# A group's scaling ahead of the next group's scores, and a new order of loads and gate rows in the first tile

**Profiler page.** How to read it: one execution, slowest core, us unless ns; L and a number is a source line. 1 busy time by engine, 2 the same in 40 slices (tenths; PEclk the granted TensorE clock), 3 DMA queues, 4 the chain that set the end, 5 groups by cost and what they waited for, 6 DMA issues and landing times.

```text
span 487.9 us, 8981 instructions
## 1 busy us (share of the span) xinstructions
PE 468.7 (96%) x3053; PEld 451.2 (92%) x3053; DVE 327.2 (67%) x640; ACT 215.1 (44%) x546; POOL 238.0 (49%) x255
## 2 busy tenths in 40 slices
PE   7998899989999999998999999998999999999996
PEld 5887899979999999998999999998999999988996
DVE  7585984958887554669888564578889532237563
ACT  2352455353645424155745424245655422245652
POOL 6431556726657225335657324245666422235673
PEclk9999999997999999999999999999999999999999
DMA  7867446172444593222454394214443310004563
GB/s 115 176 127 164 132 118 202 40 193 47 116 114 117 107 145 93 68 66 74 110 119 115 102 155 114 68 26 103 120 117 91 96 37 0 1 12 120 135 125 100
DMA packets 83129, 49.82 MB, mean 102 GB/s; under 512 B 43508, under 2 KB 81932, under 8 KB 83084
## 3 DMA queue, kind: packets, MB, share of 16 engines
q1 hardware_dynamic: 82940, 49.08, 42.4%
q10 hardware_dynamic: 144, 0.16, 0.1%
HBM read 47.23 MB, written 2.00 MB: 101 GB/s over the span
## 4 chain that ended last, share of the span: by engine, by line
PE 71%; DVE 14%; issue 6%; POOL 3%; ACT 3%; DMA 2%; SPq 0%; DVEq 0%; ACTq 0%; POOLq 0%
PE bank L1127 36%; PE bank L1140 15%; PE bank L1143 7%; PE bank L1086 4%; DVE u L866 2%; PE bank L1074 2%; DMA shared<-in_moe_w_out 2%; PE bank L1022 2%; DVE xr L820 2%; DVE xn L827 1%; DVE win L836 1%; PE bank L1081 1%; PE bank L1097 1%; POOL w L975 1%; PE bank L1179 1%
## 5 line engine op out<-in xcount | busy, mean ns | idle before, releaser
L983 POOL TENSOR_TENSOR hidT<-hid,hidT 128x384 fp32r<-128x384 f32 x112 | 117.7, 1051 | 196.8 <-ACT hidT L606 196.7
L606 ACT CAST hidT<-hid 128x384 fp32r<-128x384 f32 x112 | 57.4, 513 | 118.7 <-DVE hid L849 77.4
L1127 PE MATMUL bank<-x2T,win 128*128 128x384 f32 x512 | 102.1, 344 | 1.9 <-DVE win L836 1.1
L1127 PEld LDWEIGHTS bank<-x2T,win 128*128 128x128 f32 x512 | 90.0, 193 | 3.4 <-DVE win L836 2.1
L843 DVE SCALAR_TENSOR_TENSOR u<-th,bank 128x384 f32<-128x384 f32 x48 | 26.5, 552 | 75.9 <-ACT th L631 75.9
L1127 PE MATMUL bank<-xT,wg 128*128 128x384 f32 x384 | 75.3, 338 | 2.0 <-DVE u L843 2.0
L1127 PE MATMUL bank<-xT,wv 128*128 128x384 f32 x384 | 75.5, 339 | 0.6 <-DVE hid L849 0.6
L1127 PEld LDWEIGHTS bank<-xT,wg 128*128 128x128 f32 x384 | 65.6, 188 | 3.8 <-DVE u L843 2.3
L1127 PEld LDWEIGHTS bank<-xT,wv 128*128 128x128 f32 x384 | 66.7, 188 | 1.6 <-DVE hid L849 0.9
L1140 PE MATMUL bank<-w,hidT 128*128 128x320 f32 x360 | 63.6, 312 | 1.3 <-POOL w L975 1.2
L975 POOL TENSOR_TENSOR w<-shared,w 128x320 fp32r<-128x320 f32 x60 | 53.3, 888 | 14.2 <-ACT w L625 14.2
(11 more groups left out here) (138 smaller groups left out, 630.0 us busy)
## 6 DMA issues: line engine op xcount, KB each, us to landing
shared<-in_moe_w_out SPq DMA_DIRECT2D x38, 320.0 KB, 5.4
shared<-in_moe_w_in SPq DMA_DIRECT2D x34, 256.0 KB
dx<-m_rows SPq DMA_DIRECT2D x9, 512.0 KB, 4.1
shared<-in_moe_w_in SPq DMA_DIRECT2D x34, 128.0 KB
k_in<-in_k SPq DMA_DIRECT2D x12, 160.0 KB, 4.3
v_in<-in_v SPq DMA_DIRECT2D x12, 160.0 KB, 4.6
o_in<-in_o_gate SPq DMA_DIRECT2D x12, 160.0 KB, 4.4
shared<-in_moe_w_gate SPq DMA_DIRECT2D x6, 256.0 KB
```

The costliest lines, as they stand in the source:

```text
L606: a.copy(hidT[:, i % NH, 0], hid[:, i % 2]).then_inc(s_hid_hi, 1)
L983: gp.tensor_tensor(hidT[:, i % NH, 1], hid[:, i % 2], hidT[:, i % NH, 0].bitcast(F32), ALU.subtract).then_inc(s_hid_lo, 1)
L1127: last = te.matmul(dst, w[:, blk, col:col + P], x[:, part, xb, :], start=(n == 0), stop=(n == len(terms) - 1))
```

**Old kernel.**

| what | value |
|---|---|
| time, median of 3 runs (lowest, highest) | 489.53 us (487.44, 491.53) |
| the profiled execution: time, span | 489.75 us, 487.9 us |
| TensorE matmuls busy | 468.7 us (96%) |
| VectorE, ScalarE, GpSimd busy | 327.2 us (67%), 215.1 us (44%), 238.0 us (49%) |
| second layer's projections (L1127, x2T and win), 512 matmuls | 102.1 us busy |
| TensorE waits at L1179 (transposes of x2T), 4 times | 4.3 us in total, 2.1 us the longest |
| granted clock of TensorE over the span | 0.993 |

**Reference program.**

```python
for t in range(S):                                  # attention, per batch and head
    m_new = np.maximum(f_gate[:, :, t] + m, i_gate[:, :, t])
    f_stab = np.exp(f_gate[:, :, t] + m - m_new)
    i_stab = np.exp(i_gate[:, :, t] - m_new)
    m = m_new
    C = f_stab[:, :, None, None] * C + i_stab[:, :, None, None] * np.einsum('bhd,bhe->bhde', vt, kt)
    n = f_stab[:, :, None] * n + i_stab[:, :, None] * kt
    h_tilde = np.einsum('bhde,bhe->bhd', C, qt)
    denom = np.maximum(np.abs(np.einsum('bhd,bhd->bh', n, qt)[:, :, None]), 1.0)
    y[:, :, t] = sigmoid(o_gate[:, :, t]) * h_tilde / denom
...
xn = x / np.sqrt(np.mean(x * x, axis=-1, keepdims=True) + 1e-06) * rms_g   # first layer
g = xn @ w_gate
x = (g * (1.0 / (1.0 + np.exp(-g))) * (xn @ w_val)) @ w_out
...
h = x @ w_in                                        # second layer
out = (np.maximum(h, 0.0) + alpha * np.minimum(h, 0.0)) @ w_out2
```

**Modification.** In every tile the item `scale` of group g - 1 moves from behind the scores `S` of group g to in front of them. The prologue, built from the same list, keeps its order by two added lines. The first tile has marks of its own, by which the gate rows and the items up to the second group's stand later among the items of the first layer. On SyncE's queue the first loads of w_in no longer wait for the last piece of w_out, and the first load of the second layer's w_out now waits for it alone, and stands behind the q and k loads of group 2.

```diff
--- before.py
+++ after.py
@@ -60,8 +60,8 @@
 ATT = [("rows", n) for n in range(N_ROWS)] + [("gates", 0)]
 for _g in range(G):
 
-    ATT += [("qT", _g), ("kT", _g)] + [("norm", _g - 1)] * (_g > 0) + [("D0", _g), ("D1", _g), ("S", _g)]
-    ATT += [("scale", _g - 1)] * (_g > 0) + [("state", _g), ("inter", _g), ("intra", _g)] + [("norm", _g)] * (_g == G - 1)
+    ATT += [("qT", _g), ("kT", _g)] + [("norm", _g - 1)] * (_g > 0) + [("D0", _g), ("D1", _g)]
+    ATT += [("scale", _g - 1)] * (_g > 0) + [("S", _g), ("state", _g), ("inter", _g), ("intra", _g)] + [("norm", _g)] * (_g == G - 1)
 ATT += [("scale", G - 1)] + [("xT", g) for g in range(G)]
 MLP = [("gate", 0), ("val", 0)]
 for _j in range(1, J1):
@@ -75,13 +75,16 @@
 MARKS = [(0, 0), (2, 0), (10, 6), (14, 7), (34, 22), (35, 23), (37, 24), (38, 25), (57, 37), (58, 37), (68, 38), (69, 40), (71, 40)]
 
 
-def merged():
+FIRST_MARKS = [(0, 0), (6, 0), (11, 6), (15, 6), (16, 7)] + MARKS[4:]
+
+
+def merged(marks):
 
 
     out, k = [], 0
     for n, item in enumerate(MLP):
         out.append(("mlp", item))
-        (n0, k0), (n1, k1) = [pair for pair in zip(MARKS, MARKS[1:]) if pair[0][0] <= n + 1][-1]
+        (n0, k0), (n1, k1) = [pair for pair in zip(marks, marks[1:]) if pair[0][0] <= n + 1][-1]
         due = k0 + (k1 - k0) * (n + 1 - n0) // (n1 - n0)
         while k < due:
             out.append(("att", ATT[k]))
@@ -102,6 +105,9 @@
 PIECE_BEHIND = [("inter", 0), ("scale", 0), ("inter", 1), ("scale", 1), ("inter", 2)]
 
 OPENING = [a for a in ATT if a[0] != "xT"] + [("xT", G - 1)]
+for _g in range(1, G):
+    OPENING.remove(("scale", _g - 1))
+    OPENING.insert(OPENING.index(("S", _g)) + 1, ("scale", _g - 1))
 for _g in range(G - 1):
     OPENING.insert(OPENING.index(("intra", _g + 1)) + 1, ("xT", _g))
 
@@ -113,14 +119,14 @@
 KEEP_GATE = 5
 LATE_BEHIND = [1] + list(range(2, 2 * (len(PIECES) - EARLY) + 1, 2))
 
-MERGED = merged()
+MERGED = merged(MARKS)
 EPILOGUE = [("mlp", m) for m in MLP]
 PROLOGUE = []
 for _a in OPENING:
     PROLOGUE.append(("att", _a))
     PROLOGUE += [("weights", (k,)) for k, at in enumerate(PIECE_BEHIND) if at == _a]
 FIRST = []
-for _item in MERGED:
+for _item in merged(FIRST_MARKS):
     FIRST.append(_item)
     if _item[0] == "mlp":
         FIRST += [("weights", (EARLY + k,)) for k, at in enumerate(LATE_BEHIND) if MLP.index(_item[1]) == at]
@@ -522,14 +528,14 @@
             load_qk(1, 1)
             spread_m(1, 1)
 
-            sp.wait_ge(s_w_hi, len(PIECES))
+            sp.wait_ge(s_w_hi, len(PIECES) - 1)
             sp.wait_ge(s_wgv_lo, 2 * NPC)
             sp.wait_ge(s_wv_lo, NPC)
-            sp.wait_ge(s_wo_lo, NPC)
             for p in range(2):
                 load_win(p, p)
+            load_qk(1, 2)
+            sp.wait_ge(s_wo_lo, NPC)
             load_w2(0, 0, 0)
-            load_qk(1, 2)
             spread_m(1, 2)
             stream(0)
             store(0)
```

**Predicted.** TensorE, busy 96% of the span, was taken to bound the kernel, leaving only idle time and clock to gain. Gains of 1.7 + 1.7 + 3 less 0.5 made 5.9 us: likeliest 483.6 us, 80% range 479.5 to 488.5.

**After the run.**

| | before | changed |
|---|---|---|
| median of 4 runs (lowest, highest) | 490.27 us (487.44, 491.53) | 495.75 us (495.24, 496.94) |
| profiled execution: time, span | 489.75 us, 487.9 us | 495.24 us, 493.4 us |

What follows compares the result with a forecast made beforehand.

Steps and rivals of the forecast that it cites:

- The loads: First join: w_out load lands at 104 to 105, taking 1.7 of the 2.09 us wait; full clock behind it, about 3 us.
- The joins of the middle tiles: Transposes wait 0.85 us because xn's doubling copy precedes the accumulator copies; moving the scaling forward gains 2 x 0.85 = 1.7 us.
- Scores now follow the win splits on VectorE, perhaps 0.5 us back: On VectorE, scores come after the low-part computations of w_in pieces; claimed loss perhaps 0.5 us.
- The gate rows: First tile: their later places keep VectorE just as full; about zero, up to 1 us either way.
- The sum: Whole kernel: 1.7 + 1.7 + 3 - 0.5 = 5.9 us faster.
- The strongest way to a slower kernel: First tile: q and k push w_out past 106.4, half clock stays, gate rows stall VectorE; about 491 us; over 1% slower 0.08.

**Why the prediction was wrong.**

The forecast was 483.6 us; 495.75 us was measured, against 490.27 us before. The main cause is the scores' new place: exchanging the scaling and the scores alone took 497.1 us where the kernel before took 489.3, a loss of 7.8 us (interval of the ratio 1.0092 to 1.0199). The step of the prediction that failed is its price for that, 0.5 us.

**The loads: right.** The forecast gave them 1.7 us at the first join and 3 us from the clock. With the loads' new order alone the kernel took 485.0 us against 489.3, 4.3 us less, for a forecast of 4.7; ScalarE's wait for the w_out load fell from 2.68 to 0.58 us, and the half clock behind the join was gone. The load had landed by 104.1 us, as estimated (104 to 105). That the q and k loads in front would hold up w_out did not come true.

**The joins of the middle tiles: right at the join, worth half behind it.** The transposes' 0.85 us of waiting went, as forecast. But a wait that ends first only uncovers the next. With the scaling moved ahead of the scores for one group and the scores left alone, beside the new loads, the kernel took 485.0 us, no less than with the loads alone: TensorE was 1.0 us ahead at each join and gave 0.6 us of it back by the third projection. The wait of 0.85 us is no fixed property of that order either: with the late load described below, and no item moved, the same transposes waited 0.16 us.

**"Scores now follow the win splits on VectorE, perhaps 0.5 us back": the step that failed.** It priced an order on one engine and left out what hangs on it. Two chains did, and the forecast has a term for neither:

- pT, VectorE's product of the scores and their decay in dx, frees the tile dx for its next load. With pT 4 us later, the load began at 221.22 instead of 217.05 us, and GpSimd's subtraction on it ran behind the join, beside VectorE's chain to the next projection. A VectorE operation of 8 elements a partition took 1.26 us instead of 0.17 and ended with GpSimd's, and TensorE waited 1.97 us instead of 0.38 for the low part of a w_in piece (the win split), with half clock behind it. With a second buffer for dx, and the order of the swap, the kernel took 493.7 us instead of 497.1, and the operation 0.17 us; beside the new loads alone the same buffer gained nothing (485.7 against 485.0). With no item moved and only that load made to wait, the kernel before took 493.3 us instead of 489.7, though of the 2.9 us between the two profiles only 1.2 lie behind the first late load. The Trainium skill (SBUF — State Buffer, section "SBUF: two separate sides") says that GpSimd shares a pair of SBUF ports with VectorE, for operations in a two-port mode or with two SBUF inputs, as a lock held for a whole instruction. The trace agrees: the ends fall together, at 228.00 and 228.02 us. In which mode the operation ran no trace here shows.
- In TensorE's order the scores (1.16 us) stood between two items of the second layer, and covered a w split that is late in each of the first three tiles, behind 2.45 us of exponentials on ScalarE. Without them TensorE waits 0.82 us there and loses about 1.0 us a tile. Swapping group 2 alone, the group whose scores stand there, took 493.0 us against 489.7; giving TensorE alone its old order back took 495.3 instead of 497.1, which by itself is within the noise, but the step was gone from every tile.

Part of the 7.8 us is clock. In the twenty runs of the kernel before, the five with a mean granted clock of 0.999 or more took 487.3 to 488.8 us, the slowest, at 0.986, 492.2; a straight line through the twenty gives 0.3 us for each 0.001. The swap's runs have a mean of 0.988 against 0.995, which makes, as an estimate, 2 us of the 7.8. The late load's have 0.989 against 0.994, 1.5 us of the 3.6 by the same estimate, and the new loads' 0.999 against 0.995, 1.2 us of the 4.3 gained.

With the second dx buffer and TensorE's old order together, beside the new loads, the kernel took 489.2 us, where swap and loads took 494.1 and loads with the same second buffer 485.7. About 3.5 us of the swap stay without a separate proof; their cause is open. The waits in that run lie where pT, now behind the win splits, makes VectorE late for TensorE's next product (inter) and for the split of x2T (1.3 and 1.6 us).

**The gate rows, "about zero": wrong, and not of one cause.** The term took VectorE's busy time and not its gaps. The first row item (three scans, then a subtraction) and the second follow each other among VectorE's items in both kernels. In the kernel before they run while the next u could not have come anyway: ScalarE is waiting 2.07 us for a weight load ahead of it, and u follows its th at once. In the changed kernel VectorE is idle there for 2.02 and 1.90 us, and the same items stand in front of the u after it, whose th was ready at 58.57 us. The kernel before, then the changed one:

```profile
50.04 2.37 DVE L718 TENSOR_TENSOR_SCAN Frow<-mstack,fi 8x128 f32<-8x128 f32 x3
...
55.66 0.56 DVE L843 SCALAR_TENSOR_TENSOR u<-th,bank 128x384 f32<-128x384 f32 x1 [0.19 <-ACT th L631]
```

```profile
57.48 2.88 DVE L724 TENSOR_TENSOR_SCAN Frow<-mstack,fi 8x128 f32<-8x128 f32 x3
...
62.73 0.56 DVE L849 SCALAR_TENSOR_TENSOR u<-th,bank 128x384 f32<-128x384 f32 x1
63.43 2.28 PE L1133 MATMUL bank<-xT,wg 128*128 128x384 f32 x8 [2.69 <-DVE u L849]
```

TensorE waited 2.69 us for it, with half clock behind it. Beside the new loads the new marks cost 3.9 us (488.9 against 485.0). Moving the row items alone cost 2.0 to 2.7 us (487.7 us, against 485.7 for the loads with the second dx buffer, measured beside it, and 485.0 for the loads alone, measured earlier), with waits of 5.2 us for u. Moving the other items alone cost 2.4 to 3.1 us by the medians (488.1), but in its profile only 1.0 us of that lay behind the place where the first of them stands, so their share stays open between 1 and 3 us.

**The sum: parts that are not independent.** The marks alone, with the old loads, took 488.1 us against 489.3, since by running late the first layer also got rid of the half clock at the join, worth about 3 us, which can be saved only once. Taken in the order loads, swap, marks, the times are 489.3, 485.0, 494.1 and 495.75 us: -4.3, +9.1 and +1.6, the last of them within the noise.

The strongest way to a slower kernel that the forecast named, the q and k loads and a half clock that stays, did not happen. Only its last clause did, the stalled gate rows, and beside the swap they were the small part.

**What to carry to other kernels.**

Before an item is moved in a list that several engines walk, follow three things that it holds for others: the buffers that its last reader frees, the transfers that start then and the engine that works on what lands, and the wait that its own run time covers on the busiest engine. And a change that mends one thing should be tried alone: here the reordered loads were worth 4.3 us, and the other two parts, put in beside them, took more than twice that away.

**What the runs showed of the hardware.**

- A VectorE TENSOR_SCALAR on 128x8 elements took 1.23 to 1.28 us instead of 0.17 in every run in which it began inside a GpSimd subtraction on dx, and ended 0.02 to 0.03 us after one of the subtraction's two instructions. In the kernel before, too, it did so twice, at 204.94 and 317.18 us, where TensorE did not wait for it. The RECIPROCAL of the same size right behind it began inside the second instruction there and took its usual 0.20 us, so not every VectorE operation is held up:

```profile
204.54 2.89 POOL L941 TENSOR_TENSOR dx<-maskF,dx 128x512 f32<-128x512 f32 x2
204.94 1.26 DVE L812 TENSOR_SCALAR den<-den 128x8 f32<-128x8 f32 x1
206.23 0.20 DVE L814 RECIPROCAL den<-den 128x8 f32<-128x8 f32 x1
```

- A win split lasted 1.44 us instead of 0.55 beside the same subtraction, when only the load into dx was late; others that began inside one lasted 0.55 to 0.67 us.
- A wait of TensorE of 2.7 us for u was followed by half clock (1.2 GHz, the eight matmuls of a projection in 2.28 to 2.50 us instead of 1.55) in the changed kernel, and by none with the marks alone, at nearly the same time in the layer. The mean granted clock of one and the same kernel, the one before, lay between 0.986 and 1.000 in twenty runs; a price for a half clock is a chance, not a certainty.
- After the wait of 2.09 us at the first join, followed by transposes and narrow matmuls, the clock was half for 6.8 us, and behind the wait of 1.97 us at the second tile's join of the changed kernel for 3.4 us; behind the wait of 2.16 us at its third tile's it did not fall.
